# A delta-rule attention and MLP pipeline: a fourth inverse bank, one chain bank, and work moved from VectorE to GpSimd

### What does this kernel compute?

```python
# 1. delta rule, per sequence and head, state (48 x 48) starts at zero
k_n = k / (norm(k) + 1e-6)
for t in range(S):
    y[t] = q[t] @ state
    v_old = state.T @ k_n[t]
    state += beta[t] * outer(k_n[t], v[t] - v_old)
# 2. gated MLP, d_ff 1536
xn = x / sqrt(mean(x * x) + 1e-6) * rms_g
x2 = (silu(xn @ w_gate) * (xn @ w_val)) @ w_out
# 3. MLP with mish, d_ff 2048
h = x2 @ w_in
out = (h * tanh(log1p(exp(h)))) @ w_out
```

### Which lines change?

The inverse gets a fourth bank. The chain's bank also takes the result y and the transposed xn; for this, the state products (KU) come before the result products (Y), which wait for the state update that reads the bank. Level 1's addition of the identity goes from VectorE (two halves) to GpSimd (one full-width operation, behind the mask of level 2). The power of the norm is a step of its own on GpSimd, between the mean square and the scaling xn. The state is no longer multiplied by a keep factor in every unit; the last unit of each sequence clears it instead of updating it. The fractions of the streams are changed.

```diff
-CHAIN = ["KS", "U1", "NU", "TR", "Y", "KU"]
-NORM = ["ms", "xn"]
+CHAIN = ["KS", "U1", "NU", "TR", "KU", "Y"]
+NORM = ["ms", "pow", "xn"]
...
-"chain": (1, CHAIN, 0.0, 0.54), "norm": (1, NORM, 0.46, 0.76), "xT": (1, ["xT"], 0.8, 0.92)
+"chain": (1, CHAIN, 0.0, 0.5), "norm": (1, NORM, 0.44, 0.8), "xT": (1, ["xT"], 0.78, 0.88)
...
-        X = bank[0:3]
-        psC, psY, psG, psV, psO = bank[3:8]
+        X = bank[0:4]
+        psC, psG, psV, psO = bank[4:8]
...
 # GpSimd, inverse
+                if step == "GA3":
+                    pool.wait_ge(s_pm, pm(u, "P1b"))
+                    nc.gpsimd.tensor_tensor(Tt[:, u.par, :, :], Noff[:, u.par, 1, :, :],
+                                            ident16.unsqueeze(1).to_broadcast([P, H, P]), ALU.add).then_inc(s_tt1, 1)
 # GpSimd, norm
-                if step == "xn":
+                if step == "pow":
...
 # VectorE, inverse, level 1
-                    nc.vector.tensor_tensor(Tt[:, u.par, hs, :], Noff[:, u.par, 1, hs, :],
-                                            ident16.unsqueeze(1).to_broadcast([P, HH, P]), ALU.add).then_inc(s_tt1, 1)
 # VectorE, chain, KU
+                    if (u.c + 1) % UPB == 0:
+                        nc.vector.memset(St[:, :, :], 0.0).then_inc(s_cd, 2)
+                        return
...
-                    dve.wait_ge(s_cd, cd(u, "S"))
-                    at = slice(u.c, u.c + 1)
-                    nc.vector.tensor_scalar(St[:, :, :], St[:, :, :], keep[:, at], None, ALU.mult).then_inc(s_cd, 1)
...
 # TensorE, chain
 KS:
+                        pe.wait_ge(s_xTd, u.count(1, 0))
 Y:
-                    pe.wait_ge(s_ca, ca(u, "U_lo"))
-                    if u.back(1).exists():
-                        pe.wait_ge(s_xTd, u.count(1, 0))
+                    pe.wait_ge(s_cd, cd(u, "S"))
 KU:
+                    pe.wait_ge(s_ca, ca(u, "U_lo"))
```

More of the change, by code:

```diff
@@ L135 @@
 MASKS_AFTER.update({f"P{level - 2}": [f"{level}"] for level in range(4, LEVELS + 1)})
-STREAMS = {"x2": (-1, ["X2"], 0.34, 0.4), "mlp": (0, None, 0.0, 1.0), "chain": (1, CHAIN, 0.0, 0.54),
-           "norm": (1, NORM, 0.46, 0.76), "xT": (1, ["xT"], 0.8, 0.92), "inv": (2, None, 0.0, 1.0), "prep": (4, PREP, 0.1, 0.9)}
+STREAMS = {"x2": (-1, ["X2"], 0.34, 0.4), "mlp": (0, None, 0.0, 1.0), "chain": (1, CHAIN, 0.0, 0.5),
+           "norm": (1, NORM, 0.44, 0.8), "xT": (1, ["xT"], 0.78, 0.88), "inv": (2, None, 0.0, 1.0), "prep": (4, PREP, 0.1, 0.9)}
 AHEAD = 4
@@ L234, in build @@
         ident = sb(a, "ident", [P, P], F32)
-        keep = sb(a, "keep", [P, UNITS], F32)
         powers = sb(a, "powers", [P, 2, H], F32)
@@ L254, in build @@
         ot = sb(b, "ot", [P, KT, TILE], F32)
-        gap = sb(b, "gap", [P, 2144], F32)
+        gap = sb(b, "gap", [P, 2120], F32)
         w2o_hi = sb(b, "w2o_hi", [P, F2, DM], F32R)
@@ L339, in build @@
         PREP_N = len(PREP)
-        C_D = 6
-        CD = {"Z": 1, "Dif": 2, "Res": 3, "S": 5, "Keep": 6}
+        C_D = 5
+        CD = {"Z": 1, "Dif": 2, "Res": 3, "S": 5}
         C_A = 3
@@ L573, in _ @@
             last = Unit(UNITS - 1)
-            sp.wait_ge(s_cd, cd(last, "Keep"))
+            sp.wait_ge(s_cd, cd(last, "S"))
             sp.wait_ge(s_xTm, last.count(1, 1))
@@ L624, in masked @@
                     if level == 3:
-                        pool.wait_ge(s_tt1, u.count(HALVES, HALVES))
+                        pool.wait_ge(s_tt1, u.count(1, 1))
                 mask = const16[:, level, :].unsqueeze(1).to_broadcast([P, hs.stop - hs.start, P])
@@ L736, in norm @@
                         act.wait_ge(s_norm, norm_n(u.back(1), "ms"))
-                    nc.scalar.activation(xn[:, :], psY[:, 0:DM], ACT.Square, accum_out=small_m[:, 0:1]).then_inc(s_ysq, 1)
-                else:
+                    nc.scalar.activation(xn[:, :], psC[:, 0:DM], ACT.Square, accum_out=small_m[:, 0:1]).then_inc(s_ysq, 1)
+                elif step == "xn":
                     act.wait_ge(s_rms, u.count(1, 1))
                     act.wait_ge(s_ysq, u.count(1, 1))
-                    nc.scalar.activation(xn[:, :], psY[:, 0:DM], ACT.Copy, scale=small_m[:, 2:3]).then_inc(s_xn, 1)
+                    nc.scalar.activation(xn[:, :], psC[:, 0:DM], ACT.Copy, scale=small_m[:, 2:3]).then_inc(s_xn, 1)
             def xT(step, u):
-                act.wait_ge(s_cd, cd(u, "Keep"))
+                act.wait_ge(s_cd, cd(u, "S"))
                 if u.back(1).exists():
@@ L750, in xT @@
                     act.wait_ge(s_mmm, mmm(u.back(2), "V2"))
-                nc.scalar.copy(xT_hi[:, u.par, :, :], psY[:, 0:DM].rearrange("p (k t) -> p k t", k=KT)).then_inc(s_xTa, 1)
+                nc.scalar.copy(xT_hi[:, u.par, :, :], psC[:, 0:DM].rearrange("p (k t) -> p k t", k=KT)).then_inc(s_xTa, 1)
             def x2_out(step, u):
@@ L952, in chain @@
                                                        ALU.mult, ALU.add).then_inc(s_cd, 1)
-                    dve.wait_ge(s_cd, cd(u, "S"))
-                    at = slice(u.c, u.c + 1)
-                    nc.vector.tensor_scalar(St[:, :, :], St[:, :, :], keep[:, at], None, ALU.mult).then_inc(s_cd, 1)
             def xT(step, u):
                 dve.wait_ge(s_xTa, u.count(1, 1))
-                nc.vector.tensor_tensor(xT_lo[:, u.par, :, :], psY[:, 0:DM].rearrange("p (k t) -> p k t", k=KT),
+                nc.vector.tensor_tensor(xT_lo[:, u.par, :, :], psC[:, 0:DM].rearrange("p (k t) -> p k t", k=KT),
                                         xT_hi[:, u.par, :, :], ALU.subtract).then_inc(s_xTd, 1)
@@ L1007, in _ @@
                 nc.vector.memset(x, 0.0).then_inc(s_zero, 1)
-            nc.vector.memset(keep[:, :], 1.0).then_inc(s_zero, 1)
             nc.vector.memset(powers[:, 0, :], 0.5).then_inc(s_zero, 1)
             nc.vector.memset(powers[:, 1, :], -0.5).then_inc(s_zero, 1)
-            dve.wait_ge(s_zero, 10)
-            nc.vector.memset(keep[:, :].rearrange("p (b g) -> p b g", g=UPB)[:, :, UPB - 1:UPB], 0.0).then_inc(s_ready, 1)
+            dve.wait_ge(s_zero, 9)
+            nc.vector.memset(small_m[:, :], 0.0).then_inc(s_ready, 1)
             dve.wait_ge(s_ready, 1)
@@ L1105, in inv @@
                     if level == 2:
-                        pe.wait_ge(s_tt1, u.count(HALVES, HALVES))
+                        pe.wait_ge(s_tt1, u.count(1, 1))
                     else:
@@ L1156, in chain @@
                 elif step == "Y":
-                    pe.wait_ge(s_ca, ca(u, "U_lo"))
-                    if u.back(1).exists():
-                        pe.wait_ge(s_xTd, u.count(1, 0))
+                    pe.wait_ge(s_cd, cd(u, "S"))
                     for i in range(PAIRS):
                         for n, (w, x) in enumerate(((kq_hi, S_hi), (kq_hi, S_lo), (kq_lo, S_hi))):
-                            nc.tensor.matmul(psY[:, 2 * D * i:2 * D * (i + 1)], w[:, t, i, 1, :], x[:, i, :], start=(n == 0), stop=False,
+                            nc.tensor.matmul(psC[:, 2 * D * i:2 * D * (i + 1)], w[:, t, i, 1, :], x[:, i, :], start=(n == 0), stop=False,
                                              skip_group_check=True)
@@ L1165, in chain @@
                             for n, (w, x) in enumerate(((NA_hi, U_hi), (NA_hi, U_lo), (NA_lo, U_hi))):
-                                mm = nc.tensor.matmul(psY[:, D * h:D * (h + 1)], w[:, t, h, 1, :], x[:, h, :], start=False, stop=(n == 2),
+                                mm = nc.tensor.matmul(psC[:, D * h:D * (h + 1)], w[:, t, h, 1, :], x[:, h, :], start=False, stop=(n == 2),
                                                       skip_group_check=True)
                 elif step == "KU":
+                    pe.wait_ge(s_ca, ca(u, "U_lo"))
                     pe.wait_ge(s_kclo, u.count(1, 1))
@@ L1178, in xT @@
                 for k in range(KT):
-                    mm = nc.tensor.transpose(psY[:, k * P:(k + 1) * P], xn[:, k * P:(k + 1) * P], ident[:, :])
+                    mm = nc.tensor.transpose(psC[:, k * P:(k + 1) * P], xn[:, k * P:(k + 1) * P], ident[:, :])
                 mm.then_inc(s_xTm, 1)
```

### What did one profiled run look like?

How to read it: one execution, slowest core, us unless ns; L and a number is a source line. 1 busy time by engine, 2 the same in 40 slices (tenths; PEclk the granted TensorE clock), 3 DMA queues, 4 the chain that set the end, 5 groups by cost and what they waited for, 6 DMA issues and landing times.

```text
span 1261.1 us, 36656 instructions
## 1 busy us (share of the span) xinstructions
PE 1163.3 (92%) x15975; PEld 1024.6 (81%) x15975; DVE 678.3 (54%) x1170; ACT 588.8 (47%) x1145; POOL 520.4 (41%) x340
## 2 busy tenths in 40 slices
PE   3677999999999999999999999999999999999998
PEld 1345888888888888888888888998888888888886
DVE  5988866666666766666766676445312121212111
ACT  4445555555555555555555555546332332333222
POOL 2756666666666666666666666200000000000000
PEclk9769999999999999999999999999999999999999
DMA  3230001111111111111111100034010101010000
GB/s 124 88 95 20 21 23 28 28 27 28 27 28 28 27 28 28 27 28 27 28 28 27 28 15 15 9 121 151 1 50 1 50 1 51 1 48 4 1 26 25
DMA packets 40334, 44.50 MB, mean 35 GB/s; under 512 B 6000, under 2 KB 34288, under 8 KB 39792
## 3 DMA queue, kind: packets, MB, share of 16 engines
q1 hardware_dynamic: 40176, 42.15, 11.1%
HBM read 32.70 MB, written 9.44 MB: 33 GB/s over the span
## 4 chain that ended last, share of the span: by engine, by line
PE 65%; POOL 14%; DVE 7%; issue 7%; ACT 5%; DMA 1%; SPq 0%; ACTq 0%; DVEq 0%; POOLq 0%
PE bank L1239 16%; PE bank L1254 16%; POOL Noff L627 12%; PE bank L1201 11%; PE bank L1214 8%; PE bank L1086 4%; ACT NA_hi L676 2%; PE bank L1101 2%; DVE NA_lo L897 2%; PE bank L1115 2%; POOL kc_lo L638 1%; PE bank L1117 1%; ACT Tt L704 1%; PE bank L1141 1%; PE bank L1073 1%
## 5 line engine op out<-in xcount | busy, mean ns | idle before, releaser
L627 POOL TENSOR_TENSOR Noff<-NA_hi,const 128x1024 f16<-128x1024 f16 (+1 forms) x192 | 369.2, 1929 | 274.5 <-ACT NA_hi L676 178.0
L1029 DVE TENSOR_TENSOR g_lo<-gg,g_hi 128x512 fp32r<-128x512 f32 x96 | 66.4, 692 | 277.4 <-ACT gg L822 277.2
L819 ACT ACTIVATE g_hi<-bank 128x512 fp32r<-128x512 f32 x96 | 57.5, 599 | 255.4 <-PE bank L1239 255.4
L1201 PE MATMUL bank<-xT_hi,wg_hi 128*128 128x128 f16 x864 | 158.9, 220 | 1.5 <-DVE xT_lo L959 1.5
L1201 PE MATMUL bank<-xT_hi,wv_hi 128*128 128x128 f16 x864 | 157.9, 219 | 1.2 <-DVE hid_lo L976 1.2
L1214 PE MATMUL bank<-hid_hi,wo_hi 128*128 128x128 f16 x864 | 157.3, 219 | 1.6 <-DVE hid_lo L976 1.6
L1201 PE MATMUL bank<-xT_lo,wg_hi 128*128 128x128 f16 x864 | 158.4, 219 | 0.0
L1201 PE MATMUL bank<-xT_hi,wg_lo 128*128 128x128 f16 x864 | 158.4, 219 | 0.0
L1201 PE MATMUL bank<-xT_lo,wv_hi 128*128 128x128 f16 x864 | 157.6, 219 | 0.0
L1201 PE MATMUL bank<-xT_hi,wv_lo 128*128 128x128 f16 x864 | 157.6, 219 | 0.0
L1214 PE MATMUL bank<-hid_lo,wo_hi 128*128 128x128 f16 x864 | 157.1, 219 | 0.0
(11 more groups left out here) (147 smaller groups left out, 3250.9 us busy)
## 6 DMA issues: line engine op xcount, KB each, us to landing
stage<-w_out SPq DMA_DIRECT2D x7, 768.0 KB, 4.8
k_raw<-k_tok SPq DMA_DIRECT2D x24, 192.0 KB, 2.3
q_raw<-q_col SPq DMA_DIRECT2D x48, 96.0 KB, 2.5
v_raw<-v_tok SPq DMA_DIRECT2D x24, 192.0 KB, 2.8
x_col<-x2T SPq DMA_DIRECT2D x24, 192.0 KB, 2.0
xt_lo<-x_col SPq DMA_DIRECT2D x6, 768.0 KB, 4.3
out_col<-ot SPq DMA_DIRECT2D x6, 768.0 KB, 3.5
stage<-w_in SPq DMA_DIRECT2D x3, 1024.0 KB, 5.2
```

Of the source, the lines that this page charges most:

```text
L627: nc.gpsimd.tensor_tensor(Noff[:, u.par, level % 2, hs, :], NA_hi[:, u.tri, hs, 0, :], mask, ALU.mult).then_inc(s_pm, 1)
L819: nc.scalar.activation(g_hi[:, x.f % 4, :], HB[x.f % 4][:, :], ACT.Mish).then_inc(s_ghi, 1)
L1029: nc.vector.tensor_tensor(g_lo[:, x.f % 4, :], gg[:, x.f % 2, :], g_hi[:, x.f % 4, :].bitcast(F32), ALU.subtract).then_inc(s_glo, 1)
L1201: mm = nc.tensor.matmul(out[:, m * P:(m + 1) * P], w[:, k, f * P:(f + 1) * P], x[:, u.par, k, :], start=(k == 0 and i == 0), stop=(k == KT ...
```

### How long did it take before?

| | before |
|---|---|
| median of 3 runs | 1264.03 us |
| profiled execution, own time | 1262.94 us |
| its span in the trace | 1261.1 us |
| TensorE (PE) busy | 1163.3 us, 92% |
| weight loads (PEld) busy | 1024.6 us, 81% |
| VectorE (DVE) busy | 678.3 us, 54% |
| ScalarE (ACT) busy | 588.8 us, 47% |
| GpSimd (POOL) busy | 520.4 us, 41% |
| chain that ended last | PE 65%, POOL 14%, DVE 7%, issue 7%, ACT 5% |

### What did the forecast say?

TensorE was taken to set the pace in the first 830 us; 3.0 us of new wait less 2.1 us of old ones, 0.9 us a slot over 20 slots, gave 18 us and 1282 us. Predicted 1280 us, range 1236 to 1294.

### What happened to the run time?

Slower: a run takes 3.7% more time than it did.

The changed kernel takes 1310.68 us (median of 4 runs, 1309.45 to 1311.84) against 1264.03 us: 46.65 us more, a ratio of 1.0369 with a 95% interval of 1.0351 to 1.0387. The profiled execution took 1311.46 us, its span is 1309.5 us. From the page of the changed kernel: the busy row, TensorE's granted clock in 40 slices, and the shares of the chain that ended last.

What follows compares the result with a forecast made beforehand.

Steps and rivals of the forecast that it cites:

- the wait that the forecast named: TensorE at the transposes, each slot: some 3 us of waiting for xn, made late by the add on GpSimd.
- The three old waits of TensorE (for Pm, Tt and NA_lo): TensorE, 180 to 810 us: waits of 11.9 to 13.8 us each all go, worth 42 us over some 20 slots.
- One reason given: TensorE's wait for Pm: comes while VectorE is behind with the level-1 identity and the state update, both lightened.
- The power and xn come 13.6 us after GpSimd's run began: GpSimd's gapless stretch from 614.59 us: the add ends the power 2.1 us later, about 627.6, and xn at 628.2.
- TensorE waits 3 us for xn, net 0.9 us a slot: At the transposes: TensorE arrives about 10.4 us into GpSimd's stretch, waits some 3 us; 0.9 us a slot lost.
- The sum is 3.0 less 2.1, or 0.9 us a slot: 18 us over 20 slots, 1282 us: Each pipeline slot: 3.0 us of new wait for xn less 2.1 us of old waits gone; 18 us lost in all.
- Clearing the state only at a sequence's end, and the result products' wait for the state update, at nothing: State update: both priced at nothing, because VectorE has about a microsecond to spare there.

### Why was the prediction wrong in its size?

The direction was right, and the wait that the forecast named is there. Its cost was not: 1280 us was forecast, 1236 to 1294 as its range, and 1310.68 measured. What the forecast did not have is the fall of TensorE's clock behind that wait.

The main cause of the slowdown is the identity add put on GpSimd. It puts 2.12 us more into the unbroken run of work ahead of the norm's power, so TensorE waits 2.1 us in every slot for xn, the scaled input of the MLP, and after that wait it works at half the clock, about 3 us in most slots and nearly 7 in four of 18. With the add alone back on VectorE the kernel takes 1232.52 us instead of 1310.68, without that wait of 2.1 us (0.5 is left) and with the clock at 1.00 throughout the pipeline. With the add kept and only the power moved two operations earlier, it takes 1241.32 us. Put into the kernel before by itself, the add costs 47.8 us (1311.78 us, a single run), less than the 78.2 us here; there the clock fell in only six of 18 slots.

Point by point:

- **The three old waits of TensorE (for Pm, Tt and NA_lo), 2.1 us a slot, go.** Right: none of them is left in the changed kernel, and with the add undone the rest of the change is worth 31.4 us. The forecast had 42 us for no new wait at all; about 0.77 us a slot of new small ones were left with the add undone (13.9 us over some 18 slots). One reason given was wrong: with the add alone moved in the kernel before, the wait for Pm stayed at 0.8 us a slot, so VectorE's load of two adds was not its cause. Which of the other parts took it away was not isolated.
- **The power and xn come 13.6 us after GpSimd's run began.** Right: the run began at 613.45 us, xn ended at 626.87, 13.4 us later, and the transposes that read it started at 626.92.
- **TensorE waits 3 us for xn, net 0.9 us a slot.** The waiting itself was close: 2.1 us for xn and 0.6 for hid_lo, 2.7 in all, so 0.6 net. TensorE reached the transposes 11.3 us into the run and not at 10.4. The wait for hid_lo was not foreseen, but comes from the same add: VectorE waits for GpSimd's power of the lengths of k, and its add of eps then takes 2.09 us. With the add back on VectorE it is gone.
- **"The sum is 3.0 less 2.1, or 0.9 us a slot: 18 us over 20 slots, 1282 us".** This is the step that failed. It priced a wait at its own length and so put what the clock does behind it at nothing, without a reason. In the changed kernel each wait for xn was followed by work at half the clock: 37.6 us lost over 680 us of the pipeline, none before. With the wait filled by extra matmuls, which leaves xn as late as it was, the clock stays up and the kernel takes 1281.91 us, 28.8 us less. That this is the very sum of the forecast is in part luck: the waits grew by 0.6 us a slot and not by 0.9, and 4.0 us were lost behind the pipeline (432.1 us from the last xn to the end of the span, before 428.1). These come with the rest of the change, since they stay with the add back on VectorE; no run shows their cause.
- **Clearing the state only at a sequence's end, and the result products' wait for the state update, at nothing.** No run isolates them; no wait of TensorE for the state update shows in the changed kernel's pipeline.

Of the 46.65 us, 28.8 are thus what came back when the wait was filled, and 17.9 the rest: the balance of waits lost and won, and the loss behind the pipeline.

### What carries over to other kernels?

Before giving work to an engine that is busy 41% of the span, look for the stretch in which it has no gap and for what stands at the end of it: there a 2.12 us operation delays a 0.55 us one that ScalarE and then TensorE wait for. Moving the small, awaited operation ahead of two larger ones that are needed later gave back 69.4 of the 78.2 us that the add costs. And price a wait of TensorE with the matmuls behind it: after three waits of 0.6 to 0.8 us a slot the clock stayed at 1.00 here, while one of 2.15 us with one of 0.6 shortly ahead cost nearly twice its length, at least 1.7 us of lost clock besides the wait. Look at the granted clock behind each wait before summing up waits.

### What was not expected of the hardware?

The granted clock did not follow the length of one wait alone. In the changed kernel it fell after each of 18 waits of 2.15 us, which came 1.4 us behind the end of one of 0.61 us (in one slot, 623.36 to 624.77). With the add alone in the kernel before, TensorE stood still for 2.4 us a slot in one piece, the nearest other wait, of 0.8 us, ending 5 us ahead, and the clock stayed at 1.00 in 12 of 18 slots and fell in six (10.2 us lost). Those six waits are as long as the other twelve, 2.38 to 2.40 us, and stand at the same place of the slot, so neither the length of the waits nor their spacing decides alone. What does was not tried.

VectorE's add of eps on 128 x 8 numbers took 2.09 us in the changed kernel, where it began at 620.42 us beside a full-width mask on GpSimd (620.36 to 622.48) and ended with it; in the kernel before it took 0.16 us. Scaling k took 1.98 us before, beside such a mask, and 0.76 us after, where it began at 625.08, shortly before a mask ended, and ran on beside the small power. That power in turn took 0.86 us there instead of 0.55. The Trainium skill, "GPSIMD Engine Reference", section "8. Key points", says that GpSimd shares its SBUF interfaces with VectorE, and that they get in each other's way when a VectorE instruction has two SBUF inputs or runs in a mode with two ports. Scaling k reads two SBUF inputs, and its rows agree; in which mode the add of eps runs no run here shows. Its rows show that a small operation can last until a large one beside it has ended.
